# The router's product with the experts' rows held in TensorE and the tokens streaming, and where the last two tiles' routing is done

### Which function is being tuned?

```python
x = attn_out.transpose(0, 2, 1, 3).reshape(B * S, H * D)     # 3072 tokens x 384
x = (s * relu(x @ w_in) ** 2 + b) @ w_out                    # 384 -> 2048 -> 384
xn = x / (norm(x, axis=-1) + 1e-06)                          # the router
en = expert_emb / (norm(expert_emb, axis=-1) + 1e-06)        # 8 x 384
logits = xn @ en.T / tau
expert_idx = argmax(logits, axis=1)
gate_w = softmax(logits)[arange(N), expert_idx]
for e in range(8):                                           # 384 -> 1024 -> 384
    mask = expert_idx == e
    out[mask] = gate_w[mask, None] * (maximum(x[mask] @ w1[e], 0) @ w2[e])
```

### Which lines change?

The router's product is turned round. `router_w` is padded to 32 columns for each feature chunk (`PAD`), with a fourth block whose only nonzero column is ones. It becomes the stationary operand, and the 512 tokens of `x2_f` move. The three feature chunks write to three groups of 32 PSUM partitions of the bank `rt`, a fourth matmul with the sum of squares moving writes to the last group. They are no longer added up in PSUM: DVE copies the bank (128x512) to `routes`, and two steps later PE multiplies each 128 tokens of `routes` (stationary) with `select` (128x9, ones where a row's number modulo 32 is the expert's), which adds the three parts and puts tokens on partitions. `take_cols` then copies 128x36 as before.

The router is at step 5 and `selected` at step 7 in all tiles but the first, so in the last tile too; its routing moves from `f` 4 to 9 to `f` 6 to 11, and the split of item 0's weights begins two chunks later. For the sixth tile the router has three matmuls in item 0, the sum over chunks and the norms follow in item 1 (4 and 4 matmuls), and counts, keys and list come one item later, in items 2, 3 and 4. Its squares go from DVE to POOL, before POOL clears `acc`. `w1_raw` and `w2_raw` share a buffer with the staging of the dense weights, `sq` has two chunks instead of three.

```diff
-        stage = sb("stage", [P, SLOTS, KD * WT])
+        raw = sb("raw", [P, 2 * KD * EF])
+        stage = raw[:, 0:SLOTS * KD * WT].rearrange("p (s n) -> p s n", s=SLOTS)
...
-        w1_raw = stage[:, 0:2, :].rearrange("p s n -> p (s n)").rearrange("p (k f) -> p k f", k=KD)
-        w2_raw = sb("w2_raw", [P, KE, DM])
+        routes = sb("routes", [P, T])
+        w1_raw = raw[:, 0:KD * EF].rearrange("p (k f) -> p k f", k=KD)
+        w2_raw = raw[:, KD * EF:2 * KD * EF].rearrange("p (k d) -> p k d", k=KE)
...
+            gp.wait_ge(s["rt_mm"], EARLY)
+            squares(EARLY)
             gp.wait_ge(s["down_mm"], KF * NT + RING)
             for t in range(NT):
                 nc.gpsimd.memset(acc[:, t * SUB:(t + 1) * SUB, :], 0.0).then_inc(e["zeroed"], 1)
...
-                    if last and f >= 10:
-                        split_item_weights(0, f - 10)
+                    if last and f >= 12:
+                        split_item_weights(0, f - 12)
...
-            for f in range(KF - 10, KE):
+            for f in range(KF - 12, KE):
                 split_item_weights(0, f)
             for j in range(EARLY):
-                item(j, with_route=j == 0)
+                item(j, with_route=j == 1)
...
             def take_routes(t):
 
                 dve.wait_ge(s["rt_mm"], t)
+                nc.vector.tensor_copy(routes[:, :], rt[:, :]).then_inc(s["rt_out"], 1)
+
+            def take_cols(t):
+
+                dve.wait_ge(s["sel_mm"], t)
                 nc.vector.tensor_copy(cols[:, bass.ds(t * SUB, SUB), :],
                                              rt[:, 0:SUB * RW].rearrange("p (n r) -> p n r", r=RW)).then_inc(s["rt_out"], 1)
...
-                    if not first and not last and f == KF // 2:
+                    if not first and f == 6:
                         take_routes(t)
-                    if last and f == 4:
-                        take_routes(t)
-                    if last and f == 6:
+                    if not first and f == 7:
+                        take_cols(t)
+                    if last and f == 9:
                         route_logits(0, EARLY * SUB, 1)
-                    if last and f == 7:
                         route_choice(0, EARLY * SUB)
-                    if last and f == 8:
+                    if last and f == 10:
                         route_gates(0, EARLY * SUB, 1)
-                    if last and f == 9:
+                    if last and f == 11:
                         count_tokens(0, EARLY, 1)
                         first_items()
...
-                    if last and f >= 11:
-                        split_w2(0, f - 11)
+                    if last and f >= 13:
+                        split_w2(0, f - 13)
...
-            dve.wait_ge(s["rt_mm"], EARLY)
-            for k in range(KD):
-                dve.wait_ge(s["x2_f_ready"], KD * NT + k + 1)
-                nc.vector.tensor_tensor(sq[:, k, :], x2_f[:, k, :], x2_f[:, k, :], ALU.mult).then_inc(s["x2_sq"], 1)
-            for f in range(KF - 11, KE):
+            for f in range(KF - 13, KE):
                 split_w2(0, f)
...
-            def router(t, summed):
+            def router(t, norms):
 
-                pe.wait_ge(s["rt_out"], t + 1 if summed else t + 2)
-                pe.wait_ge(s["router_w_ready"], 1)
+
+                pe.wait_ge(s["r_ready"], 1)
                 pe.wait_ge(s["x2_f_ready"], KD * (t + 2))
+                for k in range(KD):
+                    i = nc.tensor.matmul(rt[PAD * k:PAD * (k + 1), :], router_w[:, k, :], x2_f[:, k, :], start=True, stop=True)
+                if norms:
+                    pe.wait_ge(s["sq_sum"], (KD - 1) * (t + 1) + 1)
+                    i = nc.tensor.matmul(rt[PAD * KD:P, :], router_w[:, KD, :], sq[:, 0, :], start=True, stop=True)
+                i.then_inc(s["rt_mm"], 1)
+
+            def selected(norms):
+
+                rows, width = (P, RW) if norms else (PAD * KD, E)
                 for n in range(SUB):
-                    for k in range(KD):
-                        nc.tensor.matmul(rt[:, n * RW:n * RW + E], x2_f[:, k, n * P:(n + 1) * P], router_w[:, k, :],
-                                         start=k == 0, stop=k == KD - 1)
...
+                    i = nc.tensor.matmul(rt[:, n * RW:n * RW + width], routes[0:rows, n * P:(n + 1) * P], select[0:rows, 0:width],
+                                         start=True, stop=True)
+                if not norms:
+                    pe.wait_ge(s["sq_sum"], (KD - 1) * NT + 1)
+                    for n in range(SUB):
+                        i = nc.tensor.matmul(rt[:, n * RW + E:n * RW + RW], sq[:, 0, n * P:(n + 1) * P], ones[:, 0:1],
+                                             start=True, stop=True)
+                i.then_inc(s["sel_mm"], 1)
...
-                    if not first and step == (3 if last else 6):
+                    if not first and step == 5:
+                        pe.wait_ge(s["rt_out"], 2 * t - 1)
                         router(t - 1, True)
-                    if last and step == 9:
+                    if not first and step == 7:
+                        pe.wait_ge(s["rt_out"], 2 * t)
+                        selected(True)
+                    if last and step == 11:
...
                 if j == 0:
+                    pe.wait_ge(s["rt_out"], 2 * NT)
                     router(EARLY, False)
                 if j == 1:
+                    selected(False)
+                if j == 2:
                     pe.wait_ge(r["ch"], chosen_at[1])
```

More of the change, by code:

```diff
@@ L976, in moe_and_experts @@
         ones = sb("ones", [P, 1])
-        emb, emb_sq, emb_n = (sq[0:E, n, 0:DM] for n in range(3))
-        ident = sq[0:E, 0, DM:DM + E]
+        emb, emb_sq, emb_n = (x2_f[0:E, n, 0:DM] for n in range(3))
+        ident = x2_f[0:E, 0, DM:DM + E]
         e_ss, e_nrm, e_nrmp, e_rn = (sb(n, [E, 1]) for n in ("e_ss", "e_nrm", "e_nrmp", "e_rn"))
-        router_w = sb("router_w", [P, KD, E])
+        router_w = sb("router_w", [P, KD + 1, PAD])
+        select = sb("select", [P, RW])
         tau_col, rtau = sb("tau_col", [P, 1]), sb("rtau", [P, 1])
@@ L1134, in _ @@
             nc.gpsimd.memset(zeros[:, :], 0.0).then_inc(s["made"], 1)
+            nc.gpsimd.memset(router_w[:, :, :], 0.0).then_inc(s["made"], 1)
+            nc.gpsimd.memset(select[:, :], 0.0).then_inc(s["made"], 1)
+            gp.wait_ge(s["made"], 10)
+            nc.gpsimd.memset(router_w[:, KD, 0:1], 1.0).then_inc(s["made"], 1)
+            for k in range(KD):
+                gp.wait_ge(s["made"], 11 + k)
+                nc.gpsimd.affine_select(out=select[:, 0:E], in_=select[:, 0:E], compare_op=ALU.not_equal, fill=1.0,
+                                        base=-PAD * k, pattern=[[-1, E]], channel_multiplier=1).then_inc(s["made"], 1)
+            nc.gpsimd.affine_select(out=select[:, E:RW], in_=select[:, E:RW], compare_op=ALU.not_equal, fill=1.0,
+                                    base=-PAD * KD, pattern=[[-1, 1]], channel_multiplier=1).then_inc(s["made"], 1)
             gp.sem_inc(s["sq_sum"], 1)
@@ L1139, in squares @@
                 for k in range(KD):
+                    if k == 2:
+                        gp.wait_ge(s["sq_sum"], (KD - 1) * t + 2)
                     gp.wait_ge(s["x2_f_ready"], KD * (t + 1) + k + 1)
-                    nc.gpsimd.tensor_tensor(sq[:, k, :], x2_f[:, k, :], x2_f[:, k, :], ALU.mult).then_inc(s["x2_sq"], 1)
-                for k in range(1, KD):
-                    gp.wait_ge(s["x2_sq"], KD * t + k + 1)
-                    gp.wait_ge(s["sq_sum"], (KD - 1) * t + k)
-                    nc.gpsimd.tensor_tensor(sq[:, 0, :], sq[:, 0, :], sq[:, k, :], ALU.add).then_inc(s["sq_sum"], 1)
+                    nc.gpsimd.tensor_tensor(sq[:, min(k, 1), :], x2_f[:, k, :], x2_f[:, k, :], ALU.mult).then_inc(s["x2_sq"], 1)
+                    if k > 0:
+                        gp.wait_ge(s["x2_sq"], KD * t + k + 1)
+                        nc.gpsimd.tensor_tensor(sq[:, 0, :], sq[:, 0, :], sq[:, 1, :], ALU.add).then_inc(s["sq_sum"], 1)
             gp.wait_ge(s["emb_mm"], 1)
@@ L1209, in tile @@
                                          bias=sb_col[:, 1:2]).then_inc(s["g_hi_ready"], 1)
-                    if last and f == 4:
-                        norms(0, EARLY * SUB, NT)
-                    if last and f == 6:
+                    if last and f == 7:
+                        norms(0, EARLY * SUB, 2 * EARLY + 1)
+                    if last and f == 9:
                         exponents(0, EARLY * SUB, 0)
@@ L1448, in item @@
                                                    ).then_inc(e["h_lo_ready"], 1)
-                    if t == 0:
+                    if t == 0 and f == 1:
+                        take_routes(NT)
+                    if t == 1:
                         if f == 1:
-                            take_routes(NT)
+                            take_cols(NT)
                         if f == 3:
@@ L1457, in item @@
                             route_gates(EARLY * SUB, NB, 2)
```

(6 more changed lines are left out.)

38 lines of the change are left out of this document (15 added, 23 removed).

### Where does the old version spend its time?

One profiled execution on the slowest core, in us unless ns is written; L12 is line 12 of the kernel. 1 busy time (PEld: TensorE's weight loads), 2 busy tenths in 40 slices (PEclk: granted clock), 3 DMA queues, 4 the chain that ended last, 5 costly groups with the idle time before them and its releaser, 6 DMA issues.

```text
span 1073.7 us, 27001 instructions
## 1 busy us (share of the span) xinstructions
PE 1021.6 (95%) x11103; PEld 892.1 (83%) x11103; DVE 573.9 (53%) x1064; ACT 494.3 (46%) x1007; POOL 325.0 (30%) x288
## 2 busy tenths in 40 slices
PE   3899999999999849999999999999999999999997
PEld 2799998999999737888888888888888998998986
DVE  3577777777776536543433433433456355544555
ACT  2566666666666435442332433423345343443433
POOL 4665556555556200020020200200114222221223
PEclk9699999999999979999999999999999899999999
DMA  7323333322320044010010100100135054235532
GB/s 145 66 59 82 82 78 63 74 68 68 81 67 18 17 162 147 1 59 1 1 59 0 59 0 0 59 0 0 60 118 176 1 177 146 82 126 177 177 113 92
DMA packets 135818, 79.51 MB, mean 74 GB/s; under 512 B 78840, under 2 KB 126464, under 8 KB 135712
## 3 DMA queue, kind: packets, MB, share of 16 engines
q1 hardware_dynamic: 133312, 73.27, 24.0%
q10 hardware_dynamic: 2400, 4.72, 1.2%
HBM read 63.03 MB, written 14.94 MB: 73 GB/s over the span
## 4 chain that ended last, share of the span: by engine, by line
PE 59%; DVE 2%; DMA 1%; issue 1%; ACT 1%; DVEq 0%; SPq 0%; ACTq 0%
PE m_hid L1523 28%; PE m_out L1523 28%; PE m_out L1544 1%; PE m_out L1553 1%; DMA m_stage<-in_moe_w_in_dram 1%; DVE m_ex_lo L1435 1%; DVE m_early_weights L1307 0%; DVE m_early_weights L1440 0%; ACT m_early_weights L1182 0%; DVE m_sq L1501 0%; SPq L1052 0%; DVE m_act_r L1419 0%; DVEq L1469 0%; DVEq L1467 0%; ACT m_early_weights L1241 0%
## 5 line engine op out<-in xcount | busy, mean ns | idle before, releaser
L1419 DVE SCALAR_TENSOR_TENSOR m_act_r<-m_act_r,m_sb_col 128x512 f32<-128x512 f32 x96 | 79.2, 825 | 152.4 <-ACT m_act_r L1205 152.3
L1156 POOL TENSOR_TENSOR m_early_weights<-m_stage,m_early_weights 128x384 fp32r<-128x384 f32 x64 | 70.7, 1107 | 233.5 <-ACT m_early_weights L1241 233.0
L1205 ACT ACTIVATE m_act_r<-m_hid 128x512 f32<-128x512 f32 x96 | 57.2, 595 | 150.2 <-PE m_hid L1523 150.2
L1141 POOL TENSOR_TENSOR m_sq<-m_x_f 128x512 f32<-128x512 f32 x15 | 15.2, 1040 | 335.7 <-ACT m_x_f L1225 335.7
L1523 PE MATMUL m_out<-m_early_weights,m_g_hi 128*128 128x384 f32 x448 | 116.1, 340 | 0.0
L1523 PE MATMUL m_hid<-m_x_hi,m_early_weights 128*128 128x512 f32 x288 | 100.8, 412 | 15.1 <-DVE m_x_lo L1313 15.1
L1208 ACT ACTIVATE m_g_hi<-m_act_r,m_sb_col 128x512 fp32r<-128x512 f32 x96 | 69.6, 725 | 97.6 <-DVE m_act_r L1419 97.6
L1422 DVE SCALAR_TENSOR_TENSOR m_g_lo<-m_act_r,m_sb_col,m_g_hi 128x512 fp32r<-128x512 f32 x96 | 73.0, 760 | 76.1 <-ACT m_g_hi L1208 76.1
L1523 PE MATMUL m_hid<-m_ex_hi,m_early_weights 128*128 128x512 f32 x336 | 111.5, 392 | 0.9 <-DVE m_ex_lo L1435 0.9
L583 DVE TENSOR_TENSOR a_resid_b<-a_vb,a_solve 128x384 bf16<-128x384 f32 x144 | 78.2, 551 | 54.3 <-PE a_solve L810 31.8
L1523 PE MATMUL m_out<-m_g_hi,m_early_weights 128*128 128x512 f32 x288 | 97.7, 393 | 0.3 <-DVE m_g_lo L1422 0.2
(11 more groups left out here) (203 smaller groups left out, 2434.0 us busy)
## 6 DMA issues: line engine op xcount, KB each, us to landing
m_stage<-in_moe_w_dram SPq DMA_DIRECT2D x32, 384.0 KB, 6.4
m_w_raw<-in_moe_w_dram SPq DMA_DIRECT2D x32, 384.0 KB, 6.9
a_b_rows<-in_beta_dram SPq DMA_DIRECT2D x48, 128.0 KB, 3.2
m_x_raw<-x2T_scratch SPq DMA_DIRECT2D x8, 768.0 KB, 5.1
out_dram<-m_acc SPq DMA_DIRECT2D x7, 768.0 KB, 3.9
a_k_raw<-in_k_dram SPq DMA_DIRECT2D x24, 192.0 KB, 3.4
a_q_raw<-in_q_dram SPq DMA_DIRECT2D x48, 96.0 KB, 2.7
a_v_raw<-in_v_dram SPq DMA_DIRECT2D x24, 192.0 KB, 4.1
```

What stands on the lines that cost most here:

```text
L1141: nc.gpsimd.tensor_tensor(sq[:, k, :], x2_f[:, k, :], x2_f[:, k, :], ALU.mult).then_inc(s["x2_sq"], 1)
L1156: nc.gpsimd.tensor_tensor(w1_part(1, f), w1_raw[:, :, c], f32(w1_part(0, f)), ALU.subtract).then_inc(e["w1_lo_ready"], 1)
L1205: nc.scalar.activation(act_r[:, f % RING, :], hid[f % RING][:, :], ACT.Relu).then_inc(s["relu_ready"], 1)
L1419: nc.vector.scalar_tensor_tensor(out=rr, in0=rr, scalar=sb_col[:, 0:1], in1=rr, op0=ALU.mult, op1=ALU.mult).then_inc(s["sq_ready"], 1)
```

### What were the times without the change?

| what | value |
|---|---|
| median of 3 runs | 1074.29 us (1072.34 to 1075.62) |
| the profiled execution | 1075.5 us, span 1073.7 us |
| PE busy | 1021.6 us (95%) |
| DVE, ACT, POOL busy | 573.9, 494.3, 325.0 us |
| mean granted TensorE clock | 0.972 |
| router's matmuls (L1544, L1553), busy | 16.8 and 10.7 us |

### Faster or slower?

Faster: a run takes 1.5% less time than it did.

| | before | after |
|---|---|---|
| median, us | 1073.41 (4 runs, 1072.34 to 1075.62) | 1057.53 (4 runs, 1056.67 to 1059.37) |
| profiled execution: its time, span, us | 1075.5, 1073.7 | 1059.4, 1057.6 |
| mean granted clock over the span | 0.972 | 0.981 |

The ratio is 0.9851, with a 95% interval of 0.9836 to 0.9866: about 15.9 us faster, where 20.2 were forecast. The forecast of 1054.1 was 3.4 us too low; its range of 1050.5 to 1062 held the time, but the forecast's own part of it, 1051.5 to 1057, missed it by 0.5. The gain is 4.3 us short and the time only 3.4: the forecast was taken from a median before of 1074.29, and with a fourth run that median is 1073.41. One execution of the kernel before of 3396 us, beside experiments 5 to 7, is left out throughout.

What follows compares the result with a forecast made beforehand. From the dense block on, PE alone was taken to bound the kernel. Tiles gain 14.4 us, items 5.8, sum 20.2: 1055.3 for the profiled execution, 1054.1 as median; range 1050.5 to 1062.

Steps and rivals of the forecast that it cites:

- the forecast's own part of it: Whole kernel: 1051.5 to 1057 us, the main case's range within 1050.5 to 1062, given 61 in 100.
- The router of a tile: Step 5, five tiles: four wide matmuls in column groups run together in two rounds, 1.1 us.
- Two at a time: Rival for the router: column groups overlap only in pairs, 2.0 to 2.4 us, total 1059.8; 18 in 100.
- strict order of matmuls: Router: a group's second record, needing the same columns, would hold up the next group; four or five rounds instead of two.
- The selection: Step 7 of each tile: 4 matmuls with 9 columns, 8 records, 0.9 us.
- The clock in the tiles: Five tiles: no fall of the clock behind router or selection, where falls cost 6.3 us before.
- The tiles' sum: Router, selection and clock in five tiles: 10.0 us for 24.4, gain 14.4 us.
- DVE's copy there: New 128x512 copy of the bank per tile, 0.6 to 1.0 us on DVE: costs zero, at worst 3 us a tile.
- Item 0: Wait on DVE, then a three-group router of 1.1 us: 3.1 us in place of 10.7.
- PE, which waits 0.4 us now, will wait 2.0: Item 0, before the router: DVE's chunks 4 to 7, 1.04 us each, delay the low part.
- a rival with 9 in 100: Narrow work or item 0's wait brings the clock down as now: 1061 to 1062 us; 9 in 100.
- Item 1 and the late list: Item 1: 16 records, 1.8 us; item 5's load 4 to 4.5 us later, PE wait zero; rival 2 in 100.

Runs made afterwards that it cites:

- experiment 5: Kernel before, narrow router of tiles 1 to 4 dealt over steps 5 to 8, eight records at a time: 1070.34 us, ratio 0.9958.
- experiment 6: Kernel after, with the selection of each of the five tiles done four times over, 32 narrow records in one piece: 1082.59 us, ratio 1.0076 to before.
- experiment 7: Kernel after, last tile's routing earlier, item 0's router before PE's wait, squares later in the first four tiles: 1051.75 us, ratio 0.9788 to before.
- experiment 1: Kernel after, with the router's four matmuls all in the first 32 PSUM partitions, added up there: 1075.28 us, ratio 0.9997 to before.
- experiment 2: Kernel after, with the last tile's routing and the split of item 0's weights two steps earlier, as before: 1054.46 us, ratio 0.981 to before.
- experiment 3: Kernel after, with item 0's router run on PE ahead of its wait for DVE's first low part: 1056.04 us, ratio 0.9828 to before.
- experiment 4: Kernel after, POOL starting a tile's squares only after DVE's low part of the next tile's second chunk: 1054.04 us, ratio 0.9818 to before.

### Why was the prediction right, and where its sizes were off?

**The router of a tile.** Right: the groups run side by side, 1.20 us for 1.1, and experiment 1 shows both that they need not (3.55 us in one group) and that this is where the gain lies. "Two at a time" (2.0 to 2.4 us) is ruled out by the starts within 0.02 us. The Trainium skill (TensorE: Matmul & The Clock Gate, Part 3) gave both outcomes: it has column groups start about 4 ns apart, and the trace, with 0.02 us for three such steps (7 ns each), comes near it. Its strict order of matmuls does not cost what I feared, since the second records of all groups start after the first of the last group, so none of them holds up the next group.

**The selection.** Right: 0.91 for 0.9.

**The clock in the tiles.** Right: no fall, in after and in the traces of experiments 1 to 4 and 7. Experiments 5 and 6 show the reason from both sides: 32 narrow records in four pieces keep the clock, and 32 of the new narrow records in one piece lose it.

**The tiles' sum.** Mis-sized: 12.7 us for 14.4. 0.1 a tile is the router, 0.22 the longer wait at step 2, of which four lie between the two rows (the fifth is in the 0.4 us ahead of tile 1): 1.4 of the 1.7. The last 0.3, some hundredths a tile, I can't assign. The prediction costed DVE's copy there at nothing, which held, but it took no account of `sq` having a chunk less: POOL's order changes, beside an operation of DVE that has no slack. Experiment 4 shows that POOL's squares hold PE up there, and by how much.

**Item 0.** Mis-sized: the term "PE, which waits 0.4 us now, will wait 2.0" was 2.7 in excess of a plain step. The chain was the right one (experiment 2 takes it away), but DVE made its four low parts at 1.23 us each and not at 1.04. The prediction called those 1.04 "beside POOL", and that was a wrong reading of 3.13 for three: the first of the three took 0.55, begun ahead of POOL's first, the other two 1.3 to 1.4 each. Now POOL began its own four 0.4 us ahead of DVE's, and none of DVE's is that short. And the clock fell behind this wait, 1.6 us; the prediction held that as part of a rival with 9 in 100 for the tiles and items as one. It should have been a term of its own, since the wait in item 0 and the narrow work in the tiles are different causes. Experiments 1 and 4, with the same wait and no fall, show that the wait does not always bring it. The profiled execution was the longest of the four of after; whether the other three had the fall is not on record. That the range held the time is in part luck: one fall of the clock is a mixture of the forecast and its rival, to which the prediction gave no place of its own.

**Item 1 and the late list.** Right: 1.7 to 1.8 us, and no wait on PE. ACT of after at item 5's weights:

```profile
963.28 0.53 ACT L1259 ACTIVATE m_early_weights<-m_raw 128x384 fp32r<-128x384 f32 x1 [2.78 <-DMA m_raw<-in_moe_w_dram]
...
964.98 0.58 ACT L1268 ACTIVATE m_g_hi<-m_hid 128x512 fp32r<-128x512 f32 x1
```

ACT waits 2.8 us for the load (up to 4.3 were allowed), and the hidden chunk behind it is still early for PE.

The account: 1.7 us short in the tiles, 2.4 in item 0 and 0.4 ahead of tile 1 are the 4.5 (20.2 less 15.7). Of these 3.9 have a cause: 0.5 the router, 1.1 the wait at step 2 in five tiles, 0.7 the wait in item 0, 1.6 the clock there. The remaining 0.6 are open.

### What carries over to other kernels?

A matmul with few stationary columns is worth packing only if several of them can go to different column groups and start together; one by one, with the tokens moving, they cost as much as the narrow form that they replace. Narrow records kept in one piece of 3.6 us cost their own time and, in four tiles of five here, nearly half as much again in clock: split them between wide matmuls. Where a buffer is made smaller, look at the order of work that the smaller buffer forces on its engine, and at what stands beside it without slack; and where a change adds a wait on TensorE, price a fall of the clock behind that wait as a term of its own.

### What did the runs show of the hardware that I had not expected?

- A float32 matmul with 32 stationary columns and 512 moving runs as two records 0.43 us apart, and with four column groups all four first records go before all four second ones: 1.00 us for the eight, against 3.55 in one group.
- At the full clock a weight load of 32 float32 columns has a record of 0.106 to 0.109 us, one of 128 columns of 0.187 to 0.192; the 8 records of a selection go by 0.11 apart.
- After 3.55 us on a quarter of the columns the clock stayed at 2.4 GHz (experiment 1, five tiles); inside 4.4 us of matmuls with 9 moving columns it fell to 1.2 GHz (experiment 6, tile 1). A wait of 2.94 us ahead of item 0's router was followed by a fall in two of four executions looked at (after and experiment 6; not in experiments 1 and 4).
- DVE's 128x512 operation on a tile's first chunk took 0.75 us with POOL idle (experiment 4), 1.03 to 1.36 where it began beside POOL's third square (before) and 1.40 to 1.74 where it began beside a sum (after). In all ten tiles it ended 0.55 us after that POOL operation.
